# Attention, dense layer and experts on one core: the dense layer's first two chunks inside the last attention pair, with x split in place and the side work spread over the chunks

### Which function is being tuned?

```python
# q, k, v: (4, 8, 576, 64); w_in (512, 2048), w_out (2048, 512); w_gate (512, 8), w1 (8, 512, 1024), w2 (8, 1024, 512)
# attention: mean over groups of 4 positions, softmax attention on the means, repeated 4 times,
#            plus local attention with |i - j| < 4
attn_out = out_up + softmax(where(mask, q @ k.T / 8, -1e9)) @ v
x = attn_out.transpose(0, 2, 1, 3).reshape(2304, 512)
# dense layer
h = x @ w_in
x2 = (h * cos(h)) @ w_out
# top-1 mixture of 8 experts
logits = x2 @ w_gate; idx = argmax(logits); p = softmax(logits)
out[idx == e] = p[idx == e] * (relu(x2[idx == e] @ w1[e]) @ w2[e])
```

### Which lines change?

The last pair leaves TensorE's, ScalarE's and VectorE's attention loops: its steps are written out with the hidden matmuls of chunks 0 and 1 and their elementwise work between them. x_lo is no longer a buffer of one block: it is written over xT, and TensorE reads it there at the block's position, which in the loop is a register's value; x_hi has two buffers, so the loop now covers two blocks. The four pieces of x's split for the next block go with chunks 3, 5, 7 and 9; the accumulators are copied out between the turns and the cosine of chunk 1; of the six late weight pieces one comes ahead of chunk 2 and the others with chunks 2, 4, 6, 8 and 10, between the angle and the cosine. The loads for expert 0 wait for the hidden matmuls of the last blocks, since they overwrite xT.

```diff
 DT = SD // 2
+SPLIT_AT = (3, 5, 7, 9)
...
         xT = nc.alloc_sbuf_tensor_at("xT", [P, KC, N], F32, offset=base + 128 * KIB)
         assert at[0] >= attention_end
-        x_hi = place("x_hi", [P, KC, BT], F32R)
-        x_lo = place("x_lo", [P, KC, BT], F32R)
+        x_hi = [place(f"x_hi{i}", [P, KC, BT], F32R) for i in range(2)]
...
@@ -450,18 +452,27 @@
                     sp.wait_ge(elo_done, PIECES_E * (e - 1) + n + 1)
                     sp.dma_start(dst, src).then_inc(rawe_in[n], 16)
 
-            sp.wait_ge(xs_lo, KC * BLOCKS)
-
             def expert_zero_and_last_rows():
-                for n in range(4):
-                    src = moe2_w1[0, n * P:(n + 1) * P, :]
-                    sp.dma_start(raw_e[:, n, :], src).then_inc(rawe_in[n], 16)
+
+                def load(n):
+                    if n < KC:
+                        sp.dma_start(raw_e[:, n, :], moe2_w1[0, n * P:(n + 1) * P, :]).then_inc(rawe_in[n], 16)
+                    else:
+                        c = 2 * (n - KC)
+                        sp.dma_start(raw_e[:, n, :].rearrange("p (c n) -> p c n", c=2),
+                                     moe2_w2[0, c * P:(c + 2) * P, :].rearrange("(c p) n -> p c n", c=2))\
+                            .then_inc(rawe_in[n], 16)
+
+                sp.wait_ge(xs_lo, KC * BLOCKS)
+                sp.wait_ge(h_done, FC * (BLOCKS - 1))
+                for n in (0, 3, 5, 7):
+                    load(n)
+                sp.wait_ge(h_done, FC * BLOCKS)
+                for n in (1, 2):
+                    load(n)
                 store_x2(BLOCKS - 1)
-                for n in range(4, PIECES_E):
-                    c = 2 * (n - KC)
-                    sp.dma_start(raw_e[:, n, :].rearrange("p (c n) -> p c n", c=2),
-                                 moe2_w2[0, c * P:(c + 2) * P, :].rearrange("(c p) n -> p c n", c=2))\
-                        .then_inc(rawe_in[n], 16)
+                for n in (4, 6):
+                    load(n)
             expert_zero_and_last_rows()
             with sp.Fori(1, E) as e:
                 load_expert(e)
...
 
-            def split_x(j, k):
-                if k == 0:
-
-                    at_least(act, h_done, FC * j)
-                act.activation(x_hi[:, k, :], xT[:, k, bass.ds(j * BT, BT)], ACT.Copy).then_inc(xs_hi, 1)
+            def split_x(j, par, k):
+
+                at_least(act, h_done, FC * (j - 1))
+                act.activation(x_hi[par][:, k, :], xT[:, k, bass.ds(j * BT, BT)], ACT.Copy).then_inc(xs_hi, 1)
 
             load_piece(0)
-            for i in range(-2, PAIR_ALL + 1):
+            for i in range(-2, LAST):
                 if i + 2 < PAIR_ALL:
                     turn_copy(i + 2, 0)
                     turn_copy(i + 2, 1)
...
-                    split_x(0, i - PAIR_ALL + KC)
-
-            def chunk(n, r):
+                if LAST - KC <= i < LAST:
+                    split_x(0, 0, i - LAST + KC)
+
+            def chunk_turns(n, r):
 
                 act.wait_ge(h_done, n + 1)
 
                 at_least(act, glo_done, n - 1)
                 act.activation(turns[r][:, :], ps_h[r][:, 0:BT], ACT.Copy, bias=ROUND, scale=INV_TWO_PI)\
                     .then_inc(turns_done, 1)
+
+            def chunk_cos(n, r):
                 act.wait_ge(angle_done, n + 1)
                 act.activation(angle[r][:, :], angle[r][:, :], ACT.Abs).then_inc(act_step, 1)
                 act.wait_ge(act_step, n + 1)
...
 
-            act.wait_ge(x_out, 2 * B * PAIRS)
-
-            def ff_block(j, last):
-                for f in range(FC):
-                    if f == FC - 1 and not last:
-                        for k in range(KC):
-                            split_x(j + 1, k)
-                    chunk(FC * j + f, f % 2)
+            def first_chunks():
+
+                xd_copy(LAST - 1)
+                chunk_turns(0, 0)
+                pT_copy(LAST, 0)
+                pT_copy(LAST, 1)
+                chunk_cos(0, 0)
+                chunk_turns(1, 1)
+                pT_down_copy(LAST)
+                chunk_cos(1, 1)
+                xd_copy(LAST)
+                split_ff(PIECES_EARLY)
+                load_piece(PIECES_EARLY + 1)
+                act.wait_ge(x_out, 2 * PAIR_ALL)
+
+            def ff_block(j, par, last):
+                for f in range(2 if isinstance(j, int) and j == 0 else 0, FC):
+                    n = FC * j + f
+                    chunk_turns(n, f % 2)
+
                     if f == 1 and not (isinstance(j, int) and j == 0):
                         evacuate(j - 1)
-                    if isinstance(j, int) and j == 0 and f < PIECES_FF - PIECES_EARLY:
-                        split_ff(PIECES_EARLY + f)
-                        if PIECES_EARLY + f + 1 < PIECES_FF:
-                            load_piece(PIECES_EARLY + f + 1)
-            ff_block(0, False)
-            with act.Fori(1, BLOCKS - 1) as j:
-                ff_block(j, False)
-            ff_block(BLOCKS - 1, True)
+                    if f in SPLIT_AT and not last:
+                        split_x(j + 1, 1 - par, SPLIT_AT.index(f))
+                    if isinstance(j, int) and j == 0 and f % 2 == 0 and f // 2 < PIECES_FF - PIECES_EARLY:
+                        split_ff(PIECES_EARLY + f // 2)
+                    chunk_cos(n, f % 2)
+                    if isinstance(j, int) and j == 0 and f % 2 == 0 and PIECES_EARLY + f // 2 + 1 < PIECES_FF:
+                        load_piece(PIECES_EARLY + f // 2 + 1)
+            first_chunks()
+            ff_block(0, 0, False)
+            with act.Fori(0, BLOCKS // 2 - 1) as jj:
+                ff_block(2 * jj + 1, 1, False)
+                ff_block(2 * jj + 2, 0, False)
+            ff_block(BLOCKS - 1, 1, True)
             evacuate(BLOCKS - 1)
 
 
...
 
-            def split_x(j, k):
+            def split_x(j, par, k):
+
                 dve.wait_ge(xs_hi, KC * j + k + 1)
-                dve.tensor_tensor(x_lo[:, k, :], xT[:, k, bass.ds(j * BT, BT)], f32(x_hi[:, k, :]),
-                                  ALU.subtract).then_inc(xs_lo, 1)
+                cut = bass.ds(j * BT, BT)
+                dve.tensor_tensor(x_lo[:, k, cut], xT[:, k, cut], f32(x_hi[par][:, k, :]), ALU.subtract).then_inc(xs_lo, 1)
 
             dve.memset(half_pi[:, :], HALF_PI).then_inc(consts, 1)
-            for i in range(-2, PAIR_ALL + 1):
+            for i in range(-2, LAST):
                 if 0 <= i + 1 < PAIR_ALL:
                     shift_local(i + 1)
                 if i >= 1:
...
                                          in1=angle[r][:, :], op0=ALU.mult, op1=ALU.add).then_inc(angle_done, 1)
+
+            def chunk_times(n, r):
                 dve.wait_ge(cos_done, n + 1)
-                dve.tensor_tensor(turns[r][:, :], angle[r][:, :], h, ALU.mult).then_inc(g_done, 1)
+                dve.tensor_tensor(turns[r][:, :], angle[r][:, :], ps_h[r][:, 0:BT], ALU.mult).then_inc(g_done, 1)
 
             def x2T_copy(t):
                 dve.wait_ge(x2T_done, t + 1)
                 dve.tensor_copy(x2T[:, :, :], ps_x2T[:, :].rearrange("p (c n) -> p c n", c=KC)).then_inc(x2T_out, 1)
 
-            def ff_block(j, last):
-                for f in range(FC):
-                    if f == FC - 1 and not last:
-                        for k in range(KC):
-                            split_x(j + 1, k)
-                    chunk(FC * j + f, f % 2)
+            def first_chunks():
+                combine(LAST - 1, 0)
+                combine(LAST - 1, 1)
+                for n in range(2):
+                    chunk_angle(n, n)
+                    chunk_times(n, n)
+                combine(LAST, 0)
+                combine(LAST, 1)
+                split_ff(PIECES_EARLY)
+
+            def ff_block(j, par, last):
+                for f in range(2 if isinstance(j, int) and j == 0 else 0, FC):
+                    n = FC * j + f
+                    chunk_angle(n, f % 2)
+
+                    if f in SPLIT_AT and not last:
+                        split_x(j + 1, 1 - par, SPLIT_AT.index(f))
+                    if isinstance(j, int) and j == 0 and f % 2 == 0 and f // 2 < PIECES_FF - PIECES_EARLY:
+                        split_ff(PIECES_EARLY + f // 2)
+                    chunk_times(n, f % 2)
                     if 3 <= f < 3 + TT and not (isinstance(j, int) and j == 0):
                         x2T_copy(TT * (j - 1) + f - 3)
-                    if isinstance(j, int) and j == 0 and f < PIECES_FF - PIECES_EARLY:
-                        split_ff(PIECES_EARLY + f)
-            ff_block(0, False)
-            with dve.Fori(1, BLOCKS - 1) as j:
-                ff_block(j, False)
-            ff_block(BLOCKS - 1, True)
+            first_chunks()
+            ff_block(0, 0, False)
+            with dve.Fori(0, BLOCKS // 2 - 1) as jj:
+                ff_block(2 * jj + 1, 1, False)
+                ff_block(2 * jj + 2, 0, False)
+            ff_block(BLOCKS - 1, 1, True)
             for t in range(TT):
```

(47 more changed lines are left out.)

### What did one profiled run look like?

One profiled execution on the slowest core, in us unless ns is written; L12 is line 12 of the kernel. 1 busy time (PEld: TensorE's weight loads), 2 busy tenths in 40 slices (PEclk: granted clock), 3 DMA queues, 4 the chain that ended last, 5 costly groups with the idle time before them and its releaser, 6 DMA issues.

```text
span 934.6 us, 16363 instructions
## 1 busy us (share of the span) xinstructions
PE 834.2 (89%) x5833; PEld 709.8 (76%) x5834; DVE 546.9 (59%) x835; ACT 400.1 (43%) x686; POOL 336.8 (36%) x440
## 2 busy tenths in 40 slices
PE   3868877899999999999999999934999999999996
PEld 2657656678899799798799889723888888888884
DVE  1999885666556656656656646564634625526521
ACT  3777664434334424423423433340543524525521
POOL 4998883443333333333323323301122212221221
PEclk9898897999999999999999999965999999999999
DMA  9899870200000000000000030036625526336111
GB/s 179 182 216 210 171 137 23 80 20 1 34 1 1 34 0 0 34 0 0 12 22 0 0 124 1 1 124 202 214 68 195 171 81 218 111 136 220 39 39 35
DMA packets 89020, 77.96 MB, mean 83 GB/s; under 512 B 64014, under 2 KB 68622, under 8 KB 88976
## 3 DMA queue, kind: packets, MB, share of 16 engines
q1 hardware_dynamic: 81968, 57.97, 23.4%
q0 software_dynamic: 3680, 11.02, 3.5%
q10 hardware_dynamic: 3328, 8.39, 2.8%
HBM read 67.91 MB, written 10.49 MB: 84 GB/s over the span
## 4 chain that ended last, share of the span: by engine, by line
PE 69%; DVE 18%; ACT 6%; issue 3%; DMA 1%; SPq 1%; POOL 1%; DVEq 0%; ACTq 0%; POOLq 0%
PE psum L1194 17%; PE psum L1208 17%; PE psum L1288 13%; PE psum L1305 13%; DVE angle L909 2%; PE psum L1297 2%; PE psum L1223 2%; DVE angle L906 1%; DVE turns L904 1%; ACT angle L722 1%; DVE probs L843 1%; DVE sum_l L847 1%; DVE max_l L840 1%; PE psum L1276 1%; ACT probs L657 1%
## 5 line engine op out<-in xcount | busy, mean ns | idle before, releaser
L1194 PE MATMUL psum<-x_hi,w_in 128*128 128x384 f32 x768 | 218.4, 345 | 10.2 <-DVE turns L912 9.0
L1208 PE MATMUL psum<-w_out,g_hi 128*128 128x512 f32 x576 | 182.0, 397 | 9.4 <-ACT x L734 6.4
L722 ACT ACTIVATE angle<-angle 128x384 f32<-128x384 f32 x96 | 50.4, 525 | 257.0 <-DVE angle L909 257.0
L565 POOL TENSOR_SCALAR g_hi<-turns 128x384 fp32r<-128x384 f32 x96 | 53.5, 558 | 289.4 <-DVE turns L912 287.0
L1194 PEld LDWEIGHTS psum<-x_hi,w_in 128*128 128x128 f32 x768 | 142.1, 189 | 20.0 <-DVE turns L912 14.2
L1194 PE MATMUL psum<-x_lo,w_in 128*128 128x384 f32 x384 | 130.5, 340 | 0.0
L1208 PEld LDWEIGHTS psum<-w_out,g_hi 128*128 128x128 f32 x576 | 106.4, 188 | 30.7 <-ACT x L734 6.1
L912 DVE TENSOR_TENSOR turns<-angle,psum 128x384 f32<-128x384 f32 x96 | 53.2, 555 | 120.4 <-ACT angle L724 120.4
L1288 PE MATMUL psum<-w,xg_hi 128*128 128x512 f32 x352 | 113.8, 405 | 1.4 <-DVE xg_lo L1028 1.4
L1305 PE MATMUL psum<-w,hT_hi 128*128 128x512 f32 x352 | 114.0, 405 | 0.0
L1208 PE MATMUL psum<-w_out,g_lo 128*128 128x512 f32 x288 | 113.8, 395 | 0.0
(11 more groups left out here) (153 smaller groups left out, 1250.5 us busy)
## 6 DMA issues: line engine op xcount, KB each, us to landing
raw_e<-in_moe_w_dram SPq DMA_DIRECT2D x64, 512.0 KB, 5.8
q_nat<-in_q_dram SPq DMA_DIRECT2D x32, 144.0 KB, 4.5
k_nat<-in_k_dram SPq DMA_DIRECT2D x32, 144.0 KB, 4.6
v_grp<-in_v_dram SPq DMA_DIRECT2D x16, 288.0 KB
x_rows<-x SPq DMA_DIRECT2D x18, 256.0 KB, 2.1
v_win<-in_v_dram SPq DMA_DIRECT2D x64, 70.0 KB
raw<-in_moe_w_in_dram ACTq DMA_DIRECT2D x8, 512.0 KB, 5.4
raw<-in_moe_w_out_dram ACTq DMA_DIRECT2D x8, 512.0 KB, 3.6
```

The lines of the kernel that those rows point to most:

```text
L565: pool.tensor_scalar(g_hi[r][:, :], turns[r][:, :], 1.0, 1.0, ALU.mult, ALU.mult).then_inc(ghi_done, 1)
L722: act.activation(angle[r][:, :], angle[r][:, :], ACT.Abs).then_inc(act_step, 1)
L1194: ins = pe.matmul(ps_h[r][:, 0:BT], w_in[:, a, k, cut], x[:, k, :], start=k == 0 and a == 0 and x is x_hi, stop=k == KC - 1 and a == 1)
L1208: ins = pe.matmul(ps_acc[t][:, :], g[r][:, cut], w_out[:, f, a, :], start=f == 0 and g is g_hi and a == 0, stop=f == FC - 1 and g is g_lo)
```

### How long did it take before?

| what | value |
|---|---|
| median of three runs | 937.94 us |
| the profiled execution's own time | 936.4 us |
| its span | 934.6 us, 16363 instructions |
| mean granted TensorE clock | 0.957 |
| TensorE matmul busy | 834.2 us (89%) |
| VectorE, ScalarE, GpSimd busy | 546.9, 400.1, 336.8 us |
| chain that ended last, by engine | PE 69%, DVE 18%, ACT 6% |
| hidden matmuls, two groups (L1194) | 218.4 + 130.5 us |
| accumulating matmuls, two groups (L1208) | 182.0 + 113.8 us |

### What happened to the run time?

Change in run time: -3.1%.

The changed kernel takes 908.07 us (median of five, 903.62 to 908.97) against 937.94 us: ratio 0.9688, 95% interval 0.9667 to 0.9709, that is 29.9 us less, where 19.4 were forecast; the time lies 3 us below the lower end of the range. The profiled execution took 903.62 us, with a span of 901.9 us.

The account below looks back on a forecast made before the run. TensorE was taken to bound the dense layer, so its standing still could be won: 6 + 8.5 - 2 + 8 = 20.5 us off 937.9 gives 917.5; with 1 us allowed, 918.5 us, range 911 to 928.

Parts of the forecast that it names:

- the start: From the second-last pair's weigh_down to the third hidden chunk: hidden chunks fill the last pair's waits, about 6 us sooner.
- the pieces: First six chunks, each with a weight piece to split, take 5.74 us against 4.32; the 8.5 us excess nearly goes.
- a wait for a load: The twelfth piece's load is issued just ahead of the chunk that splits it; ScalarE waits, charged 2 us.
- the edges: Block edges: TensorE's waits for copies (6.4 us) and x_lo (1.0) go, 7 us, with about 1 us of following waits.
- 1 us kept back: Allowance of 1 us for VectorE and GpSimd slowing one another.
- The rival: Looped blocks: x_lo's register address costs 0.1 us in each of 256 matmuls, 26 us more, about 943 us; slower 0.04.
- The later loads for expert 0: Expert 0's later loads have the routing stretch to land in and cost nothing.

### Why the change brought more than predicted

The kernel became 29.9 us faster because TensorE, which bounds the dense layer with one chunk every 4.20 us, no longer stands still in three places: at the dense layer's start, in its first chunks, on which the last pieces of w_in and w_out are split into high and low parts, and at the edges between its blocks. (A hidden group is the 12 matmuls for one chunk of h, an accumulating group the 9 that add that chunk to the sums.) By the starts of the same instructions in the two traces the start and the pieces gave 16.4 us together and the block edges 12.9 us. Put back one at a time, by their traces, the old start (the last pair in the attention loops, both first hidden chunks behind it) costs 8.3 us and the old place of the pieces 7.7 us (16.0 together, so they add up); the accumulators' copies and the split of x put back together cost 10.9 us.

**The direction and the three places were right.** The forecast was 918.5 us, 19.4 less, from 6 us for the start, 6.5 for the pieces (8.5 less a wait for a load), 8 for the edges and 1 us kept back. The measured terms are 8.3, 7.7 and 12.9. Every term was too small, and the 1 us kept back was not lost. The largest error, 4.9 of the 10.5 us by which the gain was missed, is in the edges.

**The edges: the sum of recorded waits is no price.** The prediction took TensorE's recorded idle time as the price: 6.4 us of waits for the accumulators' copies, 1.0 us for x_lo and about 1 us for what follows, 8 us in all. This is the step that failed. The recorded waits do add up to 8.3 us in the trace of before (here from 206 to 594 us: total, times, longest), but from start to start of TensorE's instructions the edges took 12.9 us more than after. A second thing, on what the waits were put down to, did not change the sum, because the change removed both parts.

```profile
PE psum L1208 <- ACT x L734: 6.4, 5, 1.5
PE psum L1194 <- DVE x_lo L879: 1.0, 4, 0.3
PE psum L1194 <- DVE turns L912: 0.9, 4, 0.2
```

First, the starts of matmuls tell more than the recorded idle time (the number in brackets). These are the lines of the kernel before around one edge, TensorE's and ScalarE's:

```profile
372.39 0.49 ACT L719 ACTIVATE turns<-psum 128x384 f32<-128x384 f32 x1 [0.22 <-PE psum L1194]
...
376.69 1.77 ACT L686 ACTIVATE x_hi<-xT 128x384 fp32r x4 [0.32 <-PE psum L1194]
...
378.37 0.47 ACT L719 ACTIVATE turns<-psum 128x384 f32<-128x384 f32 x1
...
379.44 0.44 PE L1194 MATMUL psum<-x_hi,w_in 128*128 128x384 f32 x1 [0.26 <-DVE x_lo L879]
...
383.62 0.44 PE L1194 MATMUL psum<-x_hi,w_in 128*128 128x384 f32 x1 [0.23 <-DVE turns L912]
...
387.93 0.34 PE L1194 MATMUL psum<-x_hi,w_in 128*128 128x384 f32 x1
...
391.03 1.55 ACT L734 ACTIVATE x<-psum 128x512 f32<-128x512 f32 x3
...
391.66 0.73 PE L1208 MATMUL psum<-w_out,g_hi 128*128 128x512 f32 x2 [1.45 <-ACT x L734]
```

A group of either kind, hidden or accumulating, takes 2.10 us when nothing stops it. The hidden group that began at 387.93 was followed 3.73 us later: 1.63 us lost, where the bracket says 1.45, and 0.1 more in the next group. The group with the x_lo stop took 2.65 and the next 2.48, so 0.55 and 0.38 lost, where the brackets say 0.26 and 0.23. All told an edge cost 2.78 us and its three brackets add up to 1.94. The record of a 384-column matmul is 0.34 us long while the next one starts 0.175 us after it, so the tail of a record covers some 0.17 us of each stop. The starts are recorded, the ends of matmuls are modelled in this profile, so 0.34 us is the profile's figure. The Trainium skill, "TensorE: Matmul & The Clock Gate", section "Step-by-step: what each phase is for", says the same of the engine: the drain of one matmul overlaps the next, so that the latency of one is longer than the spacing of many. The page's figures are for bf16; this trace, in fp32r, agrees in kind with 0.34 against 0.175 us, as far as modelled ends can show it.

Second, the wait was booked on one part where it took two. The view of waits gave 6.4 us to the copies. With the copies alone put back into their old place the edges lost 2.1 us, and the sum of TensorE's waits for them from 200 to 560 us was 0.4 us; with the split of x alone put back they lost 3.1, with no wait for a copy; with both, 10.9 us, and the waits for the copies were there again (1.49 us at the edge looked at, 6.5 in all). The mechanism can be read in ScalarE's order. For each chunk ScalarE rounds h to whole turns of the cosine, VectorE forms the angle, ScalarE the cosine and VectorE the product. The split of four pieces of x ahead of chunk 15 took ScalarE 1.77 us and VectorE 2.96 us in the kernel before, and it stood between one chunk and the next in a chain with little slack: the turns of chunk 15 began 5.98 us after those of chunk 14 (372.39 and 378.37) instead of about 4.2, and with them the cosines of chunks 0 and 1 came late. The copies, queued behind the cosine of chunk 1, began at 391.03, though their sums were complete about when the hidden group began at 387.93. Without the split there the cosine comes in time, and copies behind it begin 1.7 us after the hidden group instead of 3.1. Without the copies there the split's delay is caught up before TensorE needs the result, but for 0.74 us. That the two cost more together than apart is shown by the sums (2.1 + 3.1 against 10.9); that it is by this chain is read from the order and the times on ScalarE. The remaining 2.0 us between 10.9 and 12.9 weren't isolated: the kernel before had one x_hi, and ScalarE's split waited 0.32 us for the block's last hidden matmul, which would fit 0.3 us an edge.

**The pieces: right, a little undersized.** The forecast took 4.32 us as TensorE's own time for a chunk, read at 309.64 and 313.96 us. That chunk is not undisturbed: it lies inside a block edge, between the wait for x_lo and the wait for the copies, and its first group stands right behind a stop of 0.24 us; groups in that place took 0.1 us longer. It is 4.20, so six slow chunks of 5.74 us cost 9.2 and not 8.5. And the late load cost less than the 2 us charged: ScalarE did wait for it, 1.27 us, and TensorE lost about 0.6 us (one chunk of 4.73 us and one of 4.31 in place of 4.20).

```profile
159.67 1.06 ACT L653 ACTIVATE w_out<-raw 128x1024 fp32r<-128x1024 f32 x1 [1.27 <-DMA raw<-in_moe_w_out_dram]
```

The 1 us kept back for VectorE and GpSimd slowing one another was not needed: with a piece on every second chunk TensorE ran at 4.20 us from the chunk after that one on.

**The start: the clock was taken as given, and the new order changes it.** The forecast had the third hidden chunk 6 us sooner, with some of the new order still at the lower clock. It came 7.7 us sooner between the two traces (9.74 us after the second-last pair's weigh_down, against 17.46). In the kernel before the granted clock from 146 to 166 us was 0.69, and where it was low, matmuls of 384 columns stood 0.32 us apart, the lower of the two levels (1.2 GHz). In the changed kernel it is 1.00 there and they are 0.175 apart, at 2.4 GHz. With the start alone put back it was 0.66 again; it fell at 148.9 us, within a stop of 2.5 us that followed one of 1.2 in the last pair. So the hidden matmuls in the pair's gaps hide the gaps and also keep the clock up, and one hidden chunk's 12 matmuls at half clock cost 3.84 us instead of 2.10. The Trainium skill, the same page, section "What's actually happening", has the array's clock gated by how busy TensorE has been: by that rule filling gaps is worth more than the gaps, and these traces agree, with 0.66 where the gaps were open and 1.00 where hidden matmuls stood in them.

How much of the gain is the clock can only be estimated. From the second-last pair's weigh_down to the ninth accumulating group the old start took 55.6 us and the new one 47.0. With the old start TensorE went without a stop, at half clock, from the turning of the last pair's probabilities to the second hidden chunk in 7.73 us (149.87 to 157.60). With matmuls of no use put into the gaps of the old order, the same instructions took 5.02 us at full clock (157.01 to 162.03), of which about 0.7 are three such matmuls: 3.4 us for the clock. The third hidden chunk took 3.51 us at half clock before the accumulating matmuls followed; in the kernel before, at full clock, they followed after 2.54: 1.0 us more. So an estimate from one execution of each puts about 4.4 of the 8.6 us down to the clock, and the rest to the overlap. The whole kernel with the useless matmuls shows none of it (20.8 us below the kernel before, as without them): they started at half clock, which held up the pair ahead, and behind a stop of 3.18 us the clock fell once more.

**The rival did not come.** It said that a register's address for x_lo would cost 0.1 us in each of 256 matmuls. The 256 matmuls with such an address average 335 ns, as do those of x_lo with a fixed one, and a chunk takes 4.20 us in block 0, where the address is fixed, and in the looped blocks.

**Outside these stretches** the profiled execution of after was shorter by 1.9 us up to the weigh_down of the pair two before the last, by 0.9 from there to the next pair's (within the 16.4, at a low clock before), and by 1.5 from the 93rd accumulating group to the end. They are within what executions differ by there: over eight traces of this study that first mark fell between 138 and 146 us, and the last stretch took 338.9 to 341.8 us. The later loads for expert 0 cost nothing that shows: with them the last stretch took 338.9 us, before 340.4.

### What carries over to other kernels?

Price a stop of the bounding engine from the start of one instruction to the start of the next, less the undisturbed distance, and not by the idle time in its bracket; short stops are shown at half their cost. A wait names the last step of a chain: before pricing it, follow that engine's queue back to what made it late, because two delays in one chain can cost more together than the sum of each alone (2.1 and 3.1 us here, 10.9 together). And where work moves into TensorE's gaps, ask what the clock does in both orders.

### What was new about the hardware?

- The idle brackets of this profile, in which the ends of matmuls are modelled, understate each stop of TensorE, by 0.15 to 0.29 us in the three looked at, and a restart costs 0.1 us more in the next group (2.20 to 2.22 us against 2.10).
- The attention stretch of code that is alike reached the first mark anywhere between 138 and 146 us, with granted clocks from 0.82 to 1.00 from 100 to 146 us. It would account for most of the scatter of 2 to 9 us between executions of one kernel (the two profiled executions with the latest marks, 145.2 and 145.8 us, were the slowest of their kernels, and the two with the earliest, 138.0 and 138.6, the fastest of theirs), while the dense layer's undisturbed stretches repeat to 0.05 us (35.80 to 35.85 us for eight chunks, in eight traces).
